# Turning probabilities and normalised rows by transposing DMAs of float16 halves, in place of TensorE

**Profile.** One profiled execution on the slowest core, in us unless ns is written; L12 is line 12 of the kernel. 1 busy time (PEld: TensorE's weight loads), 2 busy tenths in 40 slices (PEclk: granted clock), 3 DMA queues, 4 the chain that ended last, 5 costly groups with the idle time before them and its releaser, 6 DMA issues.

```text
span 744.0 us, 16485 instructions
## 1 busy us (share of the span) xinstructions
PE 736.7 (99%) x6922; PEld 515.2 (69%) x6922; DVE 365.3 (49%) x787; ACT 369.6 (50%) x826; POOL 158.2 (21%) x253
## 2 busy tenths in 40 slices
PE   8999999999999999999999999999999999999998
PEld 8578856686577756785678657775777567856773
DVE  5998767435733474335543566235433653243110
ACT  5768854465535543455445653455345543542231
POOL 4541284520122003401021023311110110000000
PEclk9999999999999999999999999999999999999999
DMA  8418331120000011200001001100000000000000
GB/s 300 133 48 287 115 116 42 52 71 15 16 16 1 15 48 47 80 2 22 2 15 30 15 15 46 40 31 1 16 1 15 1 2 15 2 15 15 1 15 29
DMA packets 16121, 32.52 MB, mean 44 GB/s; under 512 B 1968, under 2 KB 5552, under 8 KB 16048
## 3 DMA queue, kind: packets, MB, share of 16 engines
q1 hardware_dynamic: 16048, 31.47, 13.0%
HBM read 26.74 MB, written 4.72 MB: 42 GB/s over the span
## 4 chain that ended last, share of the span: by engine, by line
PE 97%; DVE 1%; ACT 1%; POOL 0%; issue 0%; DVEq 0%; ACTq 0%; POOLq 0%
PE banks L837 26%; PE banks L856 25%; PE banks L818 13%; PE banks L794 12%; PE banks L745 6%; PE banks L770 5%; PE banks L731 4%; PE banks L807 2%; PE banks L865 2%; PE banks L720 2%; DVE nmax L926 0%; POOL prob L641 0%; DVE WL L958 0%; DVE pT_lo L938 0%; DVE xTl L946 0%; ACT pT_hi L1100 0%
## 5 line engine op out<-in xcount | busy, mean ns | idle before, releaser
L837 PE MATMUL banks<-x2T_hi,WH 128*128 128x256 f16 x576 | 157.1, 273 | 0.0
L837 PE MATMUL banks<-x2T_lo,WH 128*128 128x256 f16 x576 | 157.0, 273 | 0.0
L837 PE MATMUL banks<-x2T_hi,WL 128*128 128x256 f16 x576 | 157.0, 273 | 0.0
L641 POOL TENSOR_SCALAR prob<-prob,rinv 128x64 f32<-128x64 f32 (+8 forms) x144 | 80.6, 572 | 352.0 <-DVE rinv L932 352.0
L938 DVE TENSOR_TENSOR pT_lo<-banks,pT_hi 128x512 f16<-128x512 f32 (+2 forms) x128 | 73.1, 571 | 118.5 <-ACT pT_hi L1100 117.9
L1100 ACT ACTIVATE pT_hi<-banks 128x512 f16<-128x512 f32 (+2 forms) x128 | 64.2, 501 | 100.3 <-PE banks L745 76.9
L1090 ACT ACTIVATE prob<-banks,nmax 128x64 f32<-128x64 f32 (+8 forms) x144 | 75.1, 526 | 74.8 <-DVE nmax L926 48.7
L856 PE MATMUL banks<-WH,gT_hi 128*128 128x512 f16 x288 | 109.3, 380 | 0.0
L856 PE MATMUL banks<-WH,gT_lo 128*128 128x512 f16 x288 | 109.2, 379 | 0.0
L856 PE MATMUL banks<-WL,gT_hi 128*128 128x512 f16 x288 | 109.2, 379 | 0.0
L1023 DVE SCALAR_TENSOR_TENSOR gT_lo<-gbuf,gT_hi 128x512 f16<-128x512 f32 x72 | 51.2, 721 | 99.6 <-ACT gT_hi L1173 99.6
(11 more groups left out here) (102 smaller groups left out, 1240.1 us busy)
## 6 DMA issues: line engine op xcount, KB each, us to landing
w_raw<-w SPq DMA_DIRECT2D x12, 512.0 KB, 6.4
out<-osb SPq DMA_DIRECT2D x18, 256.0 KB, 2.1
q_raw<-q SPq DMA_DIRECT2D x16, 256.0 KB, 3.0
k_raw<-k SPq DMA_DIRECT2D x12, 288.0 KB, 3.0
v_raw<-va SPq DMA_DIRECT2D x12, 256.0 KB, 2.9
ln_raw<-w SPq DMA_DIRECT2D x6, 512.0 KB, 3.6
own_raw<-w SPq DMA_DIRECT2D x4, 512.0 KB, 5.2
solu<-w SPq DMA_DIRECT2D x2, 512.0 KB, 5.3
```

Source lines behind the costliest of these rows:

```text
L641: pool.tensor_scalar(of, of, rinv[:, u % 2, i:i + 1], S_X, ALU.mult, ALU.mult).then_inc(norm_done, 1)
L837: mm = pe.matmul(banks[:, MI_BANK[n % 2], G * j:G * (j + 1)], w2i(b, c, m), (x2T_hi, x2T_lo)[a][:, c], start=(c == 0 and i == 0), stop=(c ...
```

**Starting point.**

- median of 3 runs: 745.34 us (745.27 to 745.84)
- profiled execution, its own time: 746.14 us
- its span in the profile: 744.0 us
- TensorE busy: 736.7 us, 99%
- VectorE, ScalarE, GpSimd busy: 365.3, 369.6, 158.2 us
- DMA: 31.47 MB on the kernel's own queue

**Reference program.**

```python
scores = np.where(mask, scale * np.matmul(q, k.transpose(0, 1, 3, 2)), -1000000000.0)
attn = np.exp(scores - max); attn = attn / (sum + 1e-09)
x = np.matmul(attn, v)                      # heads side by side: 2304 x 512
h = x @ w_in;  solu = h * softmax(h)        # 512 -> 1024
ln = (solu - mu) / np.sqrt(var + 1e-06) * g_ln;   x = ln @ w_out        # 1024 -> 512
h = x @ w_in2; g = h * np.tanh(softplus(h));      out = g @ w_out2      # 512 -> 2048 -> 512
```

**Modification.** Both transposes leave TensorE. The halves are now made before the turning, in the layout of rows, and a DMA that transposes moves them.

- `turn(u)`: SP issues one transposing DMA for a unit, from `halves` (high half, then low half, 512, 1024, 1536, 2048 or 1280 columns of float16 for tiles 0 to 4) to `pT`. It waits for `p_lo_done` of the unit, `pad_done`, and `pv_done` of unit u-2. `value(u)` waits for `turned`.
- `high(u, i)` reads `prob` in SBUF and multiplies by `rinv`, so `norm` on GpSimd is gone; `low(u, i)` multiplies and subtracts in one instruction. `invert` has a second small instruction. There are 144 of `high` and of `low` in place of 128.
- `prob` has one buffer instead of two: `exp` waits for `low` of the unit before.
- `turn_ln(r, t)`: one transposing DMA of 2048 columns for a tile, from `ln_split` (one buffer for both tiles) to `lnT`; `solu_out` waits for both.
- `MO_BANK = (2, BC)`: the first tile of `mish_out` has a bank of its own, and waits of `solu_in` and `mish_in` on `o_copied` go or move.
- `squares` writes a buffer of its own, `v_raw` has one buffer instead of two.
- `WARM` has 250 transposes in place of 138, and all of `TIMES` is new.

```diff
-S_BANK, T_BANK, O_BANK = 0, 2, 3
+S_BANK, O_BANK = 0, 3
-WARM = (33, 17, 2, 13, 9, 2, 3, 10, 5, 12, 3, 26, 3)
-WARM_EARLY = 8
+WARM = (33, 17, 8, 32, 4, 28, 7, 8, 4, 8, 56, 32, 13)
+WARM_EARLY = 10
-        MO_BANK = (BA, BC)
+        MO_BANK = (2, BC)
+            def turn(u):
+                z, n = u % 2, 2 * all_columns(u)
+                sp.wait_ge(p_lo_done, subs(u + 1))
+                sp.wait_ge(pad_done, pads(u))
+                wait(sp, pv_done, u - 1)
+                sp.dma_start(pT[:, z, 0:n // P], halves[:, z, 0:n], transpose=True).then_inc(turned[z], 16)
+
+            def turn_ln(r, t):
+                sp.wait_ge(ln_lo, TPG * (r + 1) + t + 1)
+                wait(sp, x2_done, 2 * (r + 1))
...
+                sp.dma_start(lnT[:].rearrange("r a c n -> r (a c) n")[:, :, P * t:P * (t + 1)],
+                             ln_split[:].rearrange("r a n -> r (a n)"), transpose=True).then_inc(ln_turned, 16)
...
-            def normalise(u):
-                b, tile, p = place(u)
-                pool.wait_ge(rinv_done, u + 1)
-                for i, blk in enumerate(blocks_of(tile)):
-                    of = prob[:, u % 2, 512 * i:512 * i + width(blk)]
-                    pool.tensor_scalar(of, of, rinv[:, u % 2, i:i + 1], S_X, ALU.mult,
-                                       ALU.mult).then_inc(norm_done, 1)
...
-            def turn(u, rnd):
-                b, tile, p = place(u)
-                n = turns(u) + rnd
-                if rnd == 0:
-                    pe.wait_ge(norm_done, subs(u + 1))
-                    pe.wait_ge(pad_done, pads(u))
-                wait(pe, pT_lo_done, t_before(n) + 1)
-                for at, (i, c) in enumerate(blocks_turned(tile)[4 * rnd:4 * rnd + 4]):
-                    mm = pe.transpose(banks[:, t_bank(n), P * at:P * (at + 1)],
-                                      prob[:, u % 2, 512 * i + P * c:512 * i + P * (c + 1)], ident[:])
-                mm.then_inc(pT_done, 1)
...
-                pe.wait_ge(pT_lo_done, turns(u + 1))
+                pe.wait_ge(turned[z], 16 * (u // 2 + 1))
...
-            def turn_ln(r, t, half):
...
-                if part == 0 and c % 2 == 0:
-                    pe.wait_ge(ln_lo, 2 * TPG * (r + 2) - (c == 0))
+                if part == 0 and c == 0:
+                    pe.wait_ge(ln_turned, 16 * TPG * (r + 2))
...
+            def low(u, i):
+                z, at, n = u % 2, padded(u) * i, width(blocks_of(place(u)[1])[i])
+                dve.wait_ge(p_hi_done, subs(u) + i + 1)
+                dve.scalar_tensor_tensor(out=halves[:, z, all_columns(u) + at:all_columns(u) + at + n],
+                                         in0=prob[:, s_place(u, i):s_place(u, i) + n], scalar=rinv[:, z, i:i + 1],
+                                         in1=halves[:, z, at:at + n], op0=ALU.mult, op1=ALU.subtract).then_inc(p_lo_done, 1)
...
+            def high(u, i):
+                z, at, n = u % 2, padded(u) * i, width(blocks_of(place(u)[1])[i])
+                act.wait_ge(rinv_done, u + 1)
+                if i == 0:
+                    wait(act, turned[z], 16 * (u // 2))
+                act.activation(halves[:, z, at:at + n], prob[:, s_place(u, i):s_place(u, i) + n], ACT.Copy,
+                               scale=rinv[:, z, i:i + 1]).then_inc(p_hi_done, 1)
```

More of the change, by code:

```diff
@@ L95, in subs, with padded, all_columns @@
     return 36 * b + 8 * tile + p * len(blocks_of(tile)) if u < UNITS else 36 * BATCH
-def turns(u):
-    b, tile, p = place(u)
-    return 32 * b + 4 * sum(ROUNDS_OF[:tile]) + p * ROUNDS_OF[tile] if u < UNITS else 32 * BATCH
 def q_parts(a):
     return a + 1 + (a + 1) // 5
+def padded(u):
+    return P * chunks_of(place(u)[1])
+def all_columns(u):
+    return padded(u) * len(blocks_of(place(u)[1]))
 def pads(u):
     return 2 * (u // 4) + min(u % 4 + 1, 2)
-def blocks_turned(tile):
-    return [(i, c) for c in range(chunks_of(tile)) for i in range(len(blocks_of(tile)))]
 def s_place(u, i):
@@ L160 @@
 MISH_PARTS = [(r, n) for r in ROUNDS for n in range(N_MI)]
-TURNS = [(u, rnd) for u in N_ALL for rnd in range(ROUNDS_OF[place(u)[1]])]
+BLOCKS_OF_UNITS = [(u, i) for u in N_ALL for i in range(len(blocks_of(place(u)[1])))]
 STEPS = {
@@ L168 @@
     "max": [(u,) for u in N_ALL],
-    "exp": [(u, i) for u in N_ALL for i in range(len(blocks_of(place(u)[1])))],
+    "exp": BLOCKS_OF_UNITS,
     "invert": [(u,) for u in N_ALL],
-    "norm": [(u,) for u in N_ALL],
     "pad": [(u,) for u in N_ALL if u % 4 < 2],
-    "turn": TURNS,
-    "high": TURNS,
-    "low": TURNS,
+    "high": BLOCKS_OF_UNITS,
+    "low": BLOCKS_OF_UNITS,
+    "turn": [(u,) for u in N_ALL],
     "value": [(u,) for u in N_ALL],
@@ L185 @@
     "load_k": [(n,) for n in N_PAIRS if n >= 2],
-    "load_v": [(n,) for n in N_PAIRS if n >= 2],
+    "load_v": [(n,) for n in N_PAIRS if n >= 1],
     "k_split": [(n,) for n in N_PAIRS],
@@ L201 @@
     "norm_ln": TILES_OF_GROUPS,
-    "turn_ln": HALVES_OF_TILES,
-    "ln_high": HALVES_OF_TILES,
-    "ln_low": HALVES_OF_TILES,
+    "ln_high": TILES_OF_GROUPS,
+    "ln_low": TILES_OF_GROUPS,
+    "turn_ln": TILES_OF_GROUPS,
     "solu_out": [(r, c, part) for r in ROUNDS for part in range(2) for c in range(DMC)],
@@ new lines @@
+    "turn": (941, 1349, 2087, 2273, 2522, 2767, 3078, 3284, 3668, 4015, 5378, 5990, 7296, 7549, 9804, 10057, 11135,
[5 rows of a table added]
+    "value": (2040, 2163, 2474, 2614, 3013, 3195, 3604, 3677, 5297, 5356, 5810, 7175, 9706, 9782, 10708, 10814,
[5 rows of a table added]
+    "x_high": (2673, 3741, 7452, 10902, 14070, 15458, 17656, 22036, 27919, 29014, 31317, 35821, 37539, 42487, 44146,
+        46884, 51572, 54085, 58667, 62960),
+    "x_low": (2737, 3813, 7684, 10967, 14127, 15582, 17839, 22514, 25629, 29267, 31741, 36568, 39114, 43082, 44091,
+        46952, 51348, 54153, 60652, 61878),
@@ new lines @@
+    "norm_ln": (4477, 5248, 11471, 12567, 18878, 19796, 26166, 26998, 33554, 34311, 40447, 41226, 48215, 49073,
+        55008, 55876, 62347, 63111),
+    "ln_high": (4634, 5357, 11805, 12766, 19496, 19858, 27927, 27934, 33705, 34674, 42471, 42477, 48334, 49211,
+        54993, 55921, 62964, 63228),
+    "ln_low": (4756, 5516, 12164, 12879, 19157, 20063, 26479, 27266, 33842, 34787, 40758, 41497, 48610, 49340, 55288,
+        56144, 62627, 63379),
+    "turn_ln": (4884, 5644, 11631, 12866, 19071, 20037, 23974, 27250, 34189, 34604, 40757, 41535, 48674, 48940,
+        52830, 55871, 61534, 62957),
@@ L398 @@
+    "g_low": (8247, 8546, 8755, 8942, 9254, 9321, 9900, 10606, 15933, 16288, 16639, 16748, 16865, 17287, 17776,
[4 rows of a table added]
+    "mish_out": (10190, 10449, 10579, 10880, 11749, 11888, 12018, 12170, 12299, 12429, 12558, 12761, 12891, 13020,
[9 rows of a table added]
+    "copy_out": (17038, 19488, 21845, 27914, 29802, 32396, 37211, 42461, 44145, 45146, 51569, 53978, 58661, 62958,
+        65143, 67757, 68128, 68853),
 }
@@ L622, in _ @@
                     load_w(*of)
+                if kind == "turn":
+                    turn(*of)
+                if kind == "turn_ln":
+                    turn_ln(*of)
                 if kind == "copy_out":
@@ L690, in _ @@
                     v_split(*of)
-                if kind == "norm":
-                    normalise(*of)
                 if kind == "q_low" and of[0] % 5 < 4:
@@ L781, in solu_in @@
                 if j == 0:
-                    if r < 0:
-                        if t == 1 and half == 0:
-                            pe.wait_ge(pT_lo_done, EARLY)
-                    elif t == 0:
+                    if r >= 0 and t == 0:
                         pe.wait_ge(mish_done, N_MI * (r + 1) - 1 + half)
-                    elif half == 0:
-                        wait(pe, o_copied, TPG * r)
+                    elif r > 0 and half == 0:
+                        pe.wait_ge(o_copied, TPG * r)
                 at = P * tile % SEQ
@@ L828, in mish_in @@
                         pe.wait_ge(x2_lo, 2 * (group + 1))
-                        wait(pe, o_copied, TPG * r + 1)
                     elif n >= 2:
@@ L872, in _ @@
                     score(*of)
-                if kind == "turn":
-                    turn(*of)
                 if kind == "value":
@@ L878, in _ @@
                     solu_in(*of)
-                if kind == "turn_ln":
-                    turn_ln(*of)
                 if kind == "solu_out":
@@ L1122, in softmax_exp @@
                 act.wait_ge(nmax_done, tile + 1)
-                wait(act, ln_T, 2 * (tile - TPG + 1))
+                wait(act, ln_lo, tile - TPG + 1)
                 if r < 0:
@@ L1146, in root, with ln_high @@
                 act.activation(st[:, 10:11], st[:, 9:10], ACT.Exp, scale=-0.5).then_inc(r_done, 1)
-            def ln_high(r, t, half):
+            def ln_high(r, t):
                 tile = TPG * (r + 1) + t
-                act.wait_ge(ln_T, 2 * tile + half + 1)
-                if r == 0 and t == 0:
-                    wait_split(act, ROOMS[6][-1])
```

(9 more changed lines are left out.)

258 lines of the change are left out of this document (106 added, 152 removed), and 198 rows, old and new, of the table TIMES.

**Effect.** Run time went down by 4.8%.

The changed kernel takes **709.64 us** (median of four runs, 706.91 to 712.86) against 745.59 beside it (745.27 to 746.67): ratio 0.952, interval 0.947 to 0.956. The forecast of 706 is 3.6 us too low, inside the range, on the right side. The profiled execution lasted 708.70 us. The runs of the changed kernel scatter over 6 us, those of before over 1.4.

What follows compares the result with a forecast made beforehand. TensorE's own instruction stream was taken as the bound: 744.0 - 61.0 + 13.4 = 696.4 us, plus 7.0 and 1.0 of stalls = 704.4, plus 1.3 of execution over span gave 706 us (705.7). Range 690 to 740.

Steps and rivals of the forecast that it cites:

- TensorE as the bound: Whole kernel: TensorE, busy 736.7 of 744.0 us, sets the span; whatever leaves it leaves the span unless it starts waiting.
- 61.0 us leave TensorE: The 400 `turn` transposes (45.4 us) and 144 `turn_ln` transposes (15.6 us) go from TensorE, together 61.0 us.
- Fillers +13.4 us: 112 more filler transposes on TensorE in the first 60 us, 0.12 us each: 13.4 us added, bound 0 if all hidden.
- Layer-norm stalls 7.0 us: TensorE waits at `solu_out`: 13.2 us of chain plus D exceeds the covering work in four of nine groups, 7.0 us.
- D: Time of a transposing DMA from the end of `low` to its semaphore: taken as 4.5 us, ends 2.1 and 6.4.
- Attention stalls 1.0 us: TensorE waits at `value`: at D = 4.5 two of 80 units are short of cover, by 1.0 us together.
- "The cover is TensorE's 690 us": Work added to other engines, such as 12.8 us of small multiplications on VectorE, is off the path while TensorE stays busy.
- VectorE near 375 us: Sign to look for in the new profile: VectorE's total busy time near 375 us, from 365 and 370 for the engines before.
- Row-priced DMA: Rival: transposing DMAs pay per 256-byte row, the queue bounds at about 930 us; decides from 44 ns a row; 16 in 100.
- The clock: Rival: TensorE's waits in the first 60 us drop its clock to 1.2 GHz, kernel 722 to 736 us; 13 in 100.
- SP in the way: Rival: 98 transposes queue in SP's single order behind stores, late copies lengthen D, 726 us; 10 in 100.
- The Trainium skill's two rules: For DMA transposes: 261 GB/s, so D near 4 us and 703 us; or 1309 ns a block, 1424 us if adding up.

Runs made afterwards that it cites:

- The run with fewer blocks: Kernel before, with 252 of 400 `turn` blocks and 108 of 144 `turn_ln` blocks left out of TensorE: 716.0 us, ratio 0.9600.
- doubling D: Changed kernel with each of the 18 layer-norm transposing transfers issued twice, the second after the first landed: 791.63 us, ratio 1.061.
- the last three runs: Changed kernel with `low` computed twice in the first 12 units, 720.78 us; `high` twice instead, 716.01; product with 64 moved from VectorE to ScalarE, 708.88.
- the doubled transfers: Two runs of the changed kernel, transposing transfers issued twice, the second after the first landed: layer norm alone 791.63 us, attention alone 881.5 us.
- With copies: Changed kernel with the transposing transfers replaced by ordinary copies of the same bytes between the same buffers: 709.2 us, ratio 0.9503.
- the run with halves: Changed kernel with each attention transposing transfer issued as two halves on the same queue, without a wait between them: 727.22 us, ratio 0.977.

**Why the prediction was right, and where only the sum was.**

- **TensorE as the bound: right**, apart from the first 61 us. It is busy 98%, L745 is gone, and its busy time is 691.3 us ("near 690").
- **61.0 us leave TensorE: a little too much.** Busy time fell by 45.4 us, while the fillers grew by 11.6 (the kernel before, then the changed one):

```profile
L865 PE MATMUL banks<-ident 128*128 128x128 f32 x138 | 19.9, 299 | 1.5 <-POOL ident L680 1.5
```

```profile
L833 PE MATMUL banks<-ident 128*128 128x128 f32 x250 | 31.5, 283 | 1.5 <-POOL ident L677 1.5
```

  About 1.5 us were lost at a clock of 0.70: 45.4 + 11.6 + 1.5 = 58.5 us for 544 blocks, 108 ns each. Behind the start, where fillers play no part, it is 686.9 - 636.2 + 1.5 = 52.2 us for 482 blocks, again 108. The run with fewer blocks has 97, the chain 113 and 108. The term was mis-sized by some 2.5 us.
- **Fillers +13.4 us: wrong, measured 0.** That they stand ahead of waits was read rightly; the value was taken from the wrong end of its bound. They take 11.6 us of TensorE that would pass as waiting.
- **Layer-norm stalls 7.0 us: did not come.** D was right (4.4 for 4.5 us), the chain ahead of it too long. I read 10.5 us from a stretch where VectorE did part of the first tile's chain in the middle of the second's. The same chain in the last group of the changed kernel, first and last steps and then the issue:

```profile
633.29 1.22 DVE L934 TENSOR_REDUCE stat<-banks 128x1 f32<-128x1024 f32 x1
...
640.13 0.81 DVE L965 TENSOR_SCALAR solu<-solu,stat 128x1024 f32<-128x1024 f32 x1
640.98 1.06 ACT L1116 ACTIVATE ln_split<-solu 128x1024 f16<-128x1024 f32 x1 [1.57 <-DVE solu L965]
...
642.07 1.23 DVE L970 TENSOR_TENSOR ln_split<-solu,ln_split 128x1024 f16<-128x1024 f32 x1 [1.12 <-ACT ln_split L1116]
...
643.32 1.32 SPq L591 DMA_TRANSPOSE lnT<-ln_split  x1
```

  10.0 us from the maximum to the issue, where the prediction had 13.2; with 4.4 it is 14.4, and the 12 steps of `mish_out` that cover it end at 648.6, 15.3 us after 633.29. Less than 1 us is to spare. That fits the 9.2 us a group that doubling D cost.
- **Attention stalls 1.0 us: right in size** (1.2 us in three waits for `pT`), and of no weight.
- **"The cover is TensorE's 690 us": wrong in the start, and the step that failed.** The price of the small multiplications (12.8 us; measured 18.6) and of `low` was put at nothing because TensorE is busy 99% on average. In the first 54 us of the kernel before, VectorE is busy 44.4 us (12.3 in the first 20, then this row, its third number):

```profile
20.00:54.00 34.00, 31.95 (x347) 21.08 (x343) 32.11 (x74) 25.33 (x64) 16.89 (x29) 1.00 0.30 86
```

  32.1 of 34 us is no cover. TensorE's idle time pointed there too: the prediction put all 7.3 us of it at the two ends, but its rows make 2.1 + 3.1 = 5.2, and the other 2.1 lie in these 34 us. In the changed kernel VectorE's work up to the first `solu_out` is 13.6 + 37.0 = 50.6 us, 6.2 more, and ScalarE's 40.9 instead of 36.6. The start became 7.5 us longer, and TensorE's savings of 6.9 us there bought nothing. By the last three runs it is the chain through both engines, not VectorE's share by itself, that passes this on.
- **VectorE near 375 us: wrong, 391.8.** `low` reads two operands in SBUF, 86.7 us for 144, where the old one read PSUM, 73.1 for 128.
- **Row-priced DMA: refuted at 24 ns** a packet against the 44 that decided by the prediction's table, which was too lenient.
- **The clock: full but for 5 us** behind the one long wait, about 1.5 us. With more waits it was lower: 0.959 and 0.928 in the mean with the doubled transfers.
- **SP in the way: a small part at most.** Its issues of turning transfers take 1.4 and 1.9 us each at the median (a plain copy's 0.47 and 0.62). With copies nothing was gained, so it doesn't matter in the kernel as it is; in the run with halves it may be what cost the time.
- **The Trainium skill's two rules.** DMA: Bandwidth & Descriptors, section Latency and other measured facts, gives 261 GB/s, and the estimate from it was a D near 4 us: the trace agrees, 3.7 and 4.4. VectorE: DVE Perf Modes, section The three transpose paths, has 1309 ns for a block of 128x128 through the crossbar. Here 4 to 16 blocks land in 3.7 us, at the median, and 1088 of them lie in a kernel of 707 us, so that price doesn't add up in this kernel.

The total was right by errors that cancel. Above 744.0 - 61.0 = 683.0 us the prediction put 13.4 us of fillers and 8.0 of stalls. Measured were 23.7: 14.4 in the start, and 9.3 behind it, of which 5.9 are more waits (645.7 - 636.7 = 9.0 us after 61 us; in the kernel before 690.0 - 686.9 = 3.1 after 54), 1.5 the clock, and 1.9 the blocks' lower price. What stays open is how the start's 14.4 us divide between the engines' added work, the one `prob` buffer and D. A second `prob` buffer wasn't tried.

**What to carry to other kernels.**

A busy share of 99% for one engine is no cover for work added to another: read the first stage by itself, and where two engines pass one buffer back and forth, count the added work of both in full. Before costing a new transfer by its bandwidth, ask how much later its consumer may be served; here a landing of 4.4 us was hidden with less than 1 us to spare in the last group, and doubling it cost 9.2 us a group; landing earlier gave nothing. So try it both ways. Read a chain's length where nothing else of its engines stands in it.

**What was unexpected of the hardware.**

- A transposing transfer of 256-byte rows occupies its DMA engines 24 ns a packet. It lands nearly as soon as an ordinary copy of the same size in the layer norm (4.4 against 4.2 us for 512 KB) and later in the attention (4.6 against 3.3), and its issue takes SP 1.4 and 1.9 us at the median instead of 0.47 and 0.62.
- A VectorE instruction on SBUF can be held up for as long as a subtraction of two operands on GpSimd lasts beside it: 1.52 us for two columns beside one of 1.40, 2.24 for 512 columns beside one of 2.37. In the kernel before, `pT_lo`, whose first operand is in PSUM, never took more than 0.69 us, and L932 0.17.
